# Elu and log decay written with fewer VectorE and GpSimd operations, more ScalarE ones, and a new order of the work

### What does this kernel compute?

```python
def _attn_ref(q, k, v, a_re, a_im):            # (4, 8, 768, 48)
    mag = np.sqrt(a_re * a_re + a_im * a_im)
    scale = np.minimum(mag, 0.999) / (mag + 1e-06)
    a_re_n, a_im_n = (a_re * scale, a_im * scale)
    for t in range(S):                         # complex state S, decayed and added to at each step
        new_re = ar * S_re - ai * S_im
        new_im = ar * S_im + ai * S_re
        kv = np.einsum('bhd,bhe->bhde', k[:, :, t], v[:, :, t])
        S_re, S_im = (new_re + kv, new_im)
        y[:, :, t] = np.einsum('bhd,bhde->bhe', q[:, :, t], S_re)
    return y

def _moe_ref(x, w_in, w_out):                  # x (3072, 384), d_ff 2048
    h = x @ w_in
    g = np.where(h > 0.0, h, 1.0 * (np.exp(np.minimum(h, 0.0)) - 1.0))
    return g @ w_out

def _moe2_ref(x, w1, w2, w3, w_out):           # d_ff 768
    h = np.maximum(np.maximum(x @ w1, x @ w2), x @ w3)
    return h @ w_out
```

### Which lines change?

Elu: ScalarE took exp(h), VectorE min(., 1) - 1 and then max(h, 0) + that. Now ScalarE takes relu(-h) and exp of minus that, and VectorE takes max(exp - 1, h) in one operation. Log decay: VectorE clamped the logarithm and halved it, GpSimd subtracted ln(1 + eps/magnitude). Now all is kept doubled: ScalarE squares 1 + eps/magnitude before its logarithm, VectorE clamps and subtracts in one operation, and the exponentials behind it are scaled by 0.5. The positions of many operations are set anew in all three tables and for the weights; the core of that is shown.

```diff
     AT = {
-        ... "clamp": -15, "log_decay": -15, "decayed_a": -10, "rotate_q_b": 2, "rotate_k_b": 6,
-        "inc_b": 14, "state_add_b": 14, "store_q_b": 8,
+        ... "log_decay": -15, "decayed_a": -9, "rotate_q_b": 1, "rotate_k_b": 5,
+        "inc_b": 15, "state_add_b": 15, "store_q_b": 6,
     AT_FIRST = {
-        "inverse": -21, "clamp": -23, "log_decay": -20, "signed": -20, "arctan": -20, "angle": -17, "scan_lam": -20, "center": -18,
-        "ends": -15, "rotate_q_a": -13, "rotate_q_b": -10, "state_decay": -8, "s_b": 9, "kr_b": 12, "masked_a": 5, "masked_b": 8,
-        "y_a": 5, "y_b": 12, "inc_a": 7, "inc_b": 12, "load_qt_a": -14, "load_kt_a": -10, "store_q_b": -11, "store_k_b": -12,
-        "load_ends": -12, "tile": 5, "negative": -20, "small": -21,
+        "inverse": -19, "log_decay": -23, "signed": -18, "arctan": -19, "angle": -16, "scan_lam": -21, "center": -21,
+        "ends": -14, "rotate_q_a": -14, "rotate_q_b": -11, "state_decay": -7, "s_b": 8, "kr_b": 11, "masked_a": 4, "masked_b": 7,
+        "y_a": 4, "y_b": 11, "inc_a": 6, "inc_b": 11, "load_qt_a": -11, "load_kt_a": -12, "store_q_b": -13, "store_k_b": -11,
+        "load_ends": -6, "tile": 4, "negative": -19, "small": -22,
     AT_SECOND = {
-        "inverse": -34, "clamp": -31, "log_decay": -29, "tangent": -34, "rotate_q_b": -5, "load_v": -4, "store_q_b": -2, "tile": 17,
+        "inverse": -30, "log_decay": -31, "tangent": -28, "rotate_q_b": -2, "load_v": -2, "store_q_b": 1, "tile": 14,
     SPLIT = {
-        "w_in_high": (-4, 3, 10, 21), "w_in_low": (9, 14, 15, 27), "w_out_low": (-7, 2, 13, 28), "w_load": (-23, -4, 4, 5),
+        "w_in_high": (-4, 5, 11, 20), "w_in_low": (1, 14, 15, 26), "w_out_low": (-6, 2, 13, 28), "w_load": (-23, -7, 4, 5),
 ...
-            def log_decay(u):                       # GpSimd
-                pool.wait_ge(clp, u + 1)
-                pool.wait_ge(ln2, u + 1)
-                tt(g.t3, g.t3, g.t1, ALU.subtract).then_inc(lam, 1)
 ...
             def small(u):                           # ScalarE
                 func(g.t1, g.t3, ACT.Exp, scale=-0.5).then_inc(rmag, 1)
                 act.wait_ge(rmag, u + 1)
-                func(g.t1, g.t1, ACT.Ln, scale=EPS, bias=1.0).then_inc(ln2, 1)
+                func(g.t1, g.t1, ACT.Square, scale=EPS, bias=1.0).then_inc(onesq, 1)
+                act.wait_ge(onesq, u + 1)
+                func(g.t1, g.t1, ACT.Ln).then_inc(ln2, 1)
 ...
-                func(g.cs, g.t1, ACT.Exp)
-                func(g.sn, g.t1, ACT.Exp, scale=-1.0).then_inc(dec, 1)
+                func(g.cs, g.t1, ACT.Exp, scale=0.5)
+                func(g.sn, g.t1, ACT.Exp, scale=-0.5).then_inc(dec, 1)
 ...
             def exp_g(g):                           # ScalarE
-                func(ge[:, g % 2, :], bank[g % 2][:, :], ACT.Exp).then_inc(exd, 1)
+                func(ge[:, g % 2, :], bank[g % 2][:, :], ACT.Relu, scale=-1.0).then_inc(below, 1)
+                act.wait_ge(below, g + 1)
+                func(ge[:, g % 2, :], ge[:, g % 2, :], ACT.Exp, scale=-1.0).then_inc(exd, 1)
 ...
-            def clamp(u):                           # VectorE
-                dve.wait_ge(rmag, u + 1)
-                ts(g.t3, g.t3, 2.0 * LN_CLAMP, ALU.min, 0.5, ALU.mult).then_inc(clp, 1)
+            def log_decay(u):                       # VectorE
+                dve.wait_ge(ln2, u + 1)
+                stt(g.t3, g.t3, 2.0 * LN_CLAMP, g.t1, ALU.min, ALU.subtract).then_inc(lam, 1)
 ...
             def elu_g(g):                           # VectorE
                 dve.wait_ge(exd, g + 1)
-                ts(ge[:, g % 2, :], ge[:, g % 2, :], 1.0, ALU.min, 1.0, ALU.subtract).then_inc(em1, 1)
-                dve.wait_ge(em1, g + 1)
-                stt(ge[:, g % 2, :], bank[g % 2][:, :], 0.0, ge[:, g % 2, :], ALU.max, ALU.add).then_inc(elu, 1)
+                stt(ge[:, g % 2, :], ge[:, g % 2, :], 1.0, bank[g % 2][:, :], ALU.subtract, ALU.max).then_inc(elu, 1)
```

More of the change, by code:

```diff
@@ L55, in build @@
     AT = {
[L56 to L61, removed]
+        "square": -21, "square_im": -21, "squared": -20, "root": -17, "denominator": -17, "inverse": -13, "log_decay": -15,
+        "signed": -8, "tangent": -11, "arctan": -9, "angle": -8, "scan_lam": -10, "center": -10, "exps": -7, "ends": -5,
+        "scan_phi": -7, "reduced": -6, "decayed_a": -9, "decayed_b": -8, "sines": -4, "rotate_q_a": -4, "rotate_k_a": -2,
+        "rotate_q_b": 1, "rotate_k_b": 5, "state_decay": 3, "s_a": 6, "s_b": 10, "kr_a": 7, "kr_b": 11, "masked_a": 6,
+        "masked_b": 10, "kr_evac_a": 6, "kr_evac_b": 11, "state_decayed_a": 6, "state_decayed_b": 8, "y_a": 8, "y_b": 11,
+        "inc_a": 10, "inc_b": 15, "state_add_a": 10, "state_add_b": 15, "x_high_a": 9, "x_low_a": 9, "x_high_b": 12,
         "x_low_b": 12, "load_a": -22, "load_q": -7, "load_k": -7, "load_v": 7, "store_q_a": -3, "load_qt_a": -1,
-        "store_k_a": -2, "load_kt_a": 6, "store_q_b": 8, "load_qt_b": 8, "store_k_b": 8, "load_kt_b": 8, "store_ends": -6,
+        "store_k_a": -2, "load_kt_a": 6, "store_q_b": 6, "load_qt_b": 8, "store_k_b": 8, "load_kt_b": 8, "store_ends": -6,
         "load_ends": -4, "tile": 13, "negative": -13, "small": -15,
@@ L67, in build @@
     AT_FIRST = {
[L68 to L76, removed]
+        "square": -26, "square_im": -25, "squared": -36, "root": -24, "denominator": -29, "inverse": -19, "log_decay": -23,
@@ new lines, in build @@
+        "signed": -18, "tangent": -21, "arctan": -19, "angle": -16, "scan_lam": -21, "center": -21, "exps": -16, "ends": -14,
+        "scan_phi": -16, "reduced": -16, "decayed_a": -17, "decayed_b": -15, "sines": -15, "rotate_q_a": -14, "rotate_k_a": -12,
+        "rotate_q_b": -11, "rotate_k_b": -10, "state_decay": -7, "s_a": 0, "s_b": 8, "kr_a": 3, "kr_b": 11, "masked_a": 4,
+        "masked_b": 7, "kr_evac_a": 5, "kr_evac_b": 9, "state_decayed_a": -16, "state_decayed_b": -6, "y_a": 4, "y_b": 11,
@@ L77, in build @@
+        "inc_a": 6, "inc_b": 11, "state_add_a": 5, "state_add_b": 12, "x_high_a": 6, "x_low_a": 5, "x_high_b": 10,
+        "x_low_b": 12, "load_a": -33, "load_q": -28, "load_k": -28, "load_v": -26, "store_q_a": -15, "load_qt_a": -11,
+        "store_k_a": -15, "load_kt_a": -12, "store_q_b": -13, "load_qt_b": -7, "store_k_b": -11, "load_kt_b": -4,
+        "store_ends": -15, "load_ends": -6, "tile": 4, "negative": -19, "small": -22,
     }
     AT_SECOND = {
-        "square": -39, "square_im": -37, "squared": -38, "root": -34, "denominator": -34, "inverse": -34, "clamp": -31,
@@ L81, in build @@
[L81 to L85, removed]
@@ L86, in build @@
-        "x_low_a": 3, "x_high_b": 11, "x_low_b": 11, "load_a": -45, "load_q": -41, "load_k": -43, "load_v": -4,
-        "store_q_a": -12, "load_qt_a": -3, "store_k_a": -9, "load_kt_a": -3, "store_q_b": -2, "load_qt_b": 5, "store_k_b": 0,
-        "load_kt_b": 5, "store_ends": -23, "load_ends": -19, "tile": 17, "negative": -33, "small": -32,
+        "square": -39, "square_im": -37, "squared": -39, "root": -35, "denominator": -34, "inverse": -30, "log_decay": -31,
+        "signed": -27, "tangent": -28, "arctan": -29, "angle": -22, "scan_lam": -28, "center": -26, "exps": -27, "ends": -26,
@@ new lines, in build @@
+        "scan_phi": -22, "reduced": -22, "decayed_a": -28, "decayed_b": -14, "sines": -16, "rotate_q_a": -13, "rotate_k_a": -10,
+        "rotate_q_b": -2, "rotate_k_b": -7, "state_decay": 8, "s_a": 1, "s_b": 6, "kr_a": 3, "kr_b": 8, "masked_a": 0,
+        "masked_b": 7, "kr_evac_a": 3, "kr_evac_b": 8, "state_decayed_a": 4, "state_decayed_b": 5, "y_a": 3, "y_b": 10,
+        "inc_a": 3, "inc_b": 11, "state_add_a": 3, "state_add_b": 12, "x_high_a": 3, "x_low_a": 3, "x_high_b": 11,
+        "x_low_b": 11, "load_a": -45, "load_q": -41, "load_k": -43, "load_v": -2, "store_q_a": -13, "load_qt_a": -3,
@@ L89, in build @@
+        "store_k_a": -9, "load_kt_a": -3, "store_q_b": 1, "load_qt_b": 5, "store_k_b": 2, "load_kt_b": 5, "store_ends": -23,
+        "load_ends": -19, "tile": 14, "negative": -33, "small": -32,
     }
@@ L91, in build @@
     SPLIT = {
-        "w_in_high": (-4, 3, 10, 21), "w_out_high": (-14, 8, 16, 25), "w_in_low": (9, 14, 15, 27), "w_out_low": (-7, 2, 13, 28),
-        "w_load": (-23, -4, 4, 5),
+        "w_in_high": (-4, 5, 11, 20), "w_out_high": (-14, 8, 16, 25), "w_in_low": (1, 14, 15, 26), "w_out_low": (-6, 2, 13, 28),
+        "w_load": (-23, -7, 4, 5),
     }
@@ L223, in build @@
         ln1, ln2, den = sem("ln_magnitude_squared"), sem("ln_one_and_eps_by_magnitude"), sem("denominator")
-        rmag = sem("one_by_magnitude")
+        rmag, onesq = sem("one_by_magnitude"), sem("one_and_eps_by_magnitude_squared")
         lnd, inv = sem("ln_denominator"), sem("inverse")
-        clp, lam, tan, atn = sem("clamped"), sem("log_decay"), sem("half_tangent"), sem("half_angle")
+        lam, tan, atn = sem("twice_log_decay"), sem("half_tangent"), sem("half_angle")
         phi0, phi = sem("angle_here"), sem("angle")
```

(15 more changed lines are left out.)

### What does the profiler show before the change?

The page is one execution under the profiler, slowest core; times in us unless marked ns, Lnnn a source line. Parts: engine busy times, 40 slices in busy tenths (PEclk is TensorE's granted clock), DMA queues, the critical chain, the costliest instruction groups (busy, mean ns, idle before and its releaser), DMA issues.

```text
span 930.9 us, 14390 instructions
## 1 busy us (share of the span) xinstructions
PE 847.4 (91%) x5692; PEld 734.5 (79%) x5692; DVE 517.6 (56%) x702; ACT 419.5 (45%) x613; POOL 373.0 (40%) x272
## 2 busy tenths in 40 slices
PE   0067789899999999999999999999999999999997
PEld 0067789888888888888878888878888989898987
DVE  4858887788797878787878643553212121212020
ACT  6745746466666666666575423432121121112121
POOL 3544654444545454636454522465222131303120
PEclk9997898899999999999999999999999999999999
DMA  5396143435252625262524326003010102000000
GB/s 223 88 281 195 35 123 105 139 104 176 84 167 60 202 64 182 63 205 61 174 78 147 107 59 247 1 1 119 1 69 0 68 1 69 1 35 1 35 0 35
DMA packets 70723, 88.45 MB, mean 95 GB/s; under 512 B 15360, under 2 KB 55296, under 8 KB 70144
## 3 DMA queue, kind: packets, MB, share of 16 engines
q1 hardware_dynamic: 70656, 87.53, 30.1%
HBM read 59.13 MB, written 28.39 MB: 94 GB/s over the span
## 4 chain that ended last, share of the span: by engine, by line
PE 74%; issue 9%; DVE 7%; POOL 5%; ACT 3%; DMA 1%; POOLq 0%; SPq 0%; DVEq 0%; ACTq 0%
PE bank L1123 73%; POOL t L514 1%; DVE ge L862 1%; DVE t L868 1%; ACT t L633 1%; DVE t L862 1%; PE bank L1138 1%; POOL gl L517 1%; DVE qp L868 1%; POOL hl L517 1%; DVE ge L865 1%; POOL wol L517 1%; POOL qd L514 1%; POOL kd L514 1%; DVE kp L868 0%
## 5 line engine op out<-in xcount | busy, mean ns | idle before, releaser
L517 POOL TENSOR_TENSOR gl<-ge,gh 128x512 fp32r<-128x512 f32 x96 | 131.1, 1366 | 146.1 <-ACT gh L633 146.1
L868 DVE TENSOR_TENSOR hm<-bank,hm 128x512 f32<-128x512 f32 x72 | 49.8, 692 | 226.6 <-PE bank L1123 224.7
L1123 PE MATMUL bank<-xh,wih 128*128 128x512 f32 (+1 forms) x336 | 126.9, 378 | 9.7 <-DVE xl L868 9.7
L517 POOL TENSOR_TENSOR hl<-hm,hh 128x512 fp32r<-128x512 f32 x36 | 46.5, 1292 | 205.8 <-ACT hh L633 205.8
L1123 PE MATMUL bank<-gh,woh 128*128 128x512 f32 (+1 forms) x336 | 124.2, 370 | 5.2 <-POOL gl L517 4.8
L1123 PE MATMUL bank<-xh,wal 128*128 128x512 f32 x324 | 126.2, 389 | 0.0
L1123 PE MATMUL bank<-xl,wah 128*128 128x512 f32 x324 | 126.2, 389 | 0.0
L1123 PE MATMUL bank<-xh,wah 128*128 128x512 f32 x324 | 126.1, 389 | 0.0
L1123 PE MATMUL bank<-xh,wil 128*128 128x512 f32 (+1 forms) x336 | 122.2, 364 | 0.0
L1123 PE MATMUL bank<-xl,wih 128*128 128x512 f32 (+1 forms) x336 | 122.0, 363 | 0.0
L1123 PE MATMUL bank<-gl,woh 128*128 128x512 f32 (+1 forms) x336 | 121.6, 362 | 0.0
(11 more groups left out here) (83 smaller groups left out, 1681.8 us busy)
## 6 DMA issues: line engine op xcount, KB each, us to landing
q_cols<-qp SPq DMA_DIRECT2D x24, 384.0 KB, 2.8
k_cols<-kp SPq DMA_DIRECT2D x24, 384.0 KB, 3.0
qt<-q_cols SPq DMA_DIRECT2D x24, 384.0 KB, 3.7
kt<-k_cols SPq DMA_DIRECT2D x24, 384.0 KB, 3.9
vv<-in_v SPq DMA_DIRECT2D x12, 448.0 KB, 5.5
ar<-in_a_re SPq DMA_DIRECT2D x12, 384.0 KB, 3.6
ai<-in_a_im SPq DMA_DIRECT2D x12, 384.0 KB, 4.2
qd<-in_q SPq DMA_DIRECT2D x12, 384.0 KB, 4.2
```

What stands on the lines that cost most here:

```text
L517: return nc.gpsimd.tensor_tensor(dst, whole, high.bitcast(f32), ALU.subtract)
L868: return nc.vector.tensor_tensor(dst, a, b, op)
L1123: return nc.tensor.matmul(dst, lhsT, rhs, start=start, stop=stop)
```

### What were the times without the change?

| what | value |
|---|---|
| time before | 930.88 us, median of 3 (930.5 to 932.2) |
| profiled execution, its own time | 932.65 us |
| its span | 930.9 us |
| PE busy | 847.4 us (91%), 5692 matmuls |
| DVE busy | 517.6 us (56%), 702 instructions |
| ACT busy | 419.5 us (45%), 613 instructions |
| POOL busy | 373.0 us (40%), 272 instructions |
| mean granted clock | 0.981 |

### What was expected?

TensorE was taken to set the end, with time to win only in the first 200 us; 2 us, perhaps 1 or 2 more, 2 to 3 and about 1 made about 6 us: 925 us, between 918 and 932.

### Faster or slower?

New time over old: 0.9899, so faster.

The changed kernel takes 922.62 us (median of 4, 919.69 to 923.18) against 931.52 us (median of 4, 930.5 to 932.2): ratio 0.9899, 95% interval 0.9875 to 0.9923, so 9 us or 1.0% faster. A second series gave 922.78 us and 0.9907 (0.9892 to 0.9923). The profiled execution took 923.18 us, its span is 921.4 us.

What follows compares the result with a forecast made beforehand.

Steps and rivals of the forecast that it cites:

- the first chain: Before TensorE's first k columns: clamp and difference become one VectorE operation behind one more on ScalarE; 2 us off 48.4 us.
- short waits: TensorE's 23 us of short waits, among them xl, sc and gl, in the first 200 us: 2 to 3 us off.
- TensorE sets the end: From 200 us on TensorE is 98% busy or more, hiding Elu's cost; the time to win lies in the first 200 us.
- work moves from the fuller list to the emptier one: From 100 to 200 us VectorE is busy 84.20 us, ScalarE 57.71; 96 operations leave VectorE, about as many reach ScalarE.
- ScalarE becoming the late engine: While attention and first layer overlap, ScalarE's list becomes late; with new waits, 937 us; slower was given 0.15.
- new waits through the new order: New positions open TensorE waits followed by the lower clock; two of 3 us give 937 us; slower was given 0.15.
- How VectorE's operations cost: The 96 Elu operations taken from VectorE: 0.43 us each in the median, up to 3.18 us when held up.
- The term of the clock: Where a short wait goes in the first 200 us, TensorE regains time at the higher clock: about 1 us.
- The new positions: New order of stores and loads might bring k's columns sooner: 1 or 2 us more off the 48.4 us wait.

### Why was the prediction right in direction and range, and which of its terms were off?

The kernel became 9 us faster, 922.6 against 931.5 us; 925 was forecast, 918 to 932, a gain of 6 us. The main cause of the outcome is VectorE's load: the new Elu takes one of its two operations from VectorE's list while attention and first layer overlap. With the new Elu alone, in the old order and with the old log decay, the kernel took 924.4 us against 931.2, 7 us of the 9; with the old Elu put back into the changed kernel it took 935.4, nearly 13 us more. The forecast sum, terms of 6 to 8 us taken at 6, came near in part by luck: it booked most of the gain on the first chain and on short waits, and did not price the Elu's share as such.

- **That TensorE sets the end and only the first 200 us have something to give** was right. Following VectorE's last Elu operation of each group through both kernels, the changed one is 1.0 us behind at group 7 (133 us), 8.4 us ahead at group 15 (186 us) and 9.8 us ahead at the last group (613 us). So 9.4 us came between 130 and 195 us and 1.4 us in the 430 us behind. That what the Elu costs behind 200 us is hidden holds for this change and not in general: when the first operation of the old Elu was made 0.26 us longer in the median, the last group came 13.1 us later, and only 2.5 us of that were there at group 15.
- **That work moves from the fuller list to the emptier one and that ScalarE can bear it** was right. VectorE's busy time fell by 78 us, ScalarE's rose by 68, and TensorE's waits show ScalarE with one of 2.6 us. The rival, ScalarE becoming the late engine (937 us), did not come about; its other half, new waits through the new order, came in one place (9.5 us for the mask in place of 5.6, ahead of the first group) and was made up for later.
- **How VectorE's operations cost** was seen too small: the argument priced the Elu operation that goes at 0.43 us with some held up. Between 80 and 200 us its mean in the kernel before was 1.09 us; at 134 us it took 3.18 us beside a GpSimd operation, and TensorE waited for the mask that stood behind it in VectorE's list. Standing still is not all of it: when the operation was 0.26 us longer in the median over the 96 groups, with its mean between 80 and 200 us unchanged, the kernel before became 14 us slower, GpSimd being held longer too (11.3 us). How the cost divides between standing still, length and GpSimd's time stays open.
- **The term of the clock was too small**: 1 us was put in for time at the higher clock regained. The granted clock between 100 and 200 us was 0.90 before and 0.97 after. Busy time times the missing clock there is 8.7 us before, 1.4 us with the new Elu alone and 2.7 us in the changed kernel. By this estimate some 6 us of that stretch's gain is TensorE working at 2.4 rather than 1.2 GHz, more than the 5.2 us of idle that went. This is read from rows; no run changed the clock there by itself.
- **The term of the short waits** was 2 to 3 us; those on VectorE's xl, on the mask, on GpSimd's gl and on the state went from 24.6 to 15.2 us, while new ones on ScalarE's kr and VectorE's Elu came to 4.4. The net is 5.0 us in that profile and nothing in a second one of the changed kernel (20.2 and 4.4 us), in which TensorE worked faster ahead of the waits between 60 and 80 us and so waited longer. The size of this term therefore stays open; in both profiles the idle time between 100 and 200 us fell by 5.2 us.
- **The term of the first chain, 2 us off the first wait and 1 or 2 more**, had the right size for the first matmul (48.4 to 46.2 us) and the wrong place in the sum. The 2.2 us were gone before the first group: TensorE waited 9.5 us for the mask in place of 5.6, and the first group came 1.8 us later than before. Nor does the new form shorten the chain by itself: alone, in the old order, it put the first matmul at 49.7 us and left the time unchanged (932.1 against 931.2 us). In the new order it did bring the 2 us (46.2 us, against 48.1 with the old log decay put back). When idle work let the first scores run in 2.05 us in place of 3.75, nothing behind them moved by more than 0.15 us.
- **The new positions** were given no more than 1 or 2 us. They are worth 8 us for the kernel that has both new forms (922.6 against 930.5 us in the old order), and cost 3 to 4 us for the one that has neither (935.0 against 931.2), for the one with the new Elu alone (928.2 against 924.4) and for the one with the new log decay alone (935.4 against 932.1). The log decay cost 6 us beside the new Elu in the old order (930.5 against 924.4) and gained 5.6 in the new (922.6 against 928.2). So the forecast sum came near for a reason that it did not state: the Elu gave 7 us, and log decay and order together about 2, which is not clear of noise.

What makes one order fit one set of forms is not shown operation by operation. A single small edit gives an idea of its size: with one 6-column copy replaced by a 6-column subtraction ahead of its neighbour the first group came 1.9 us sooner and the kernel took 926.3 us, 3.5 us above the changed one.

### What carries over to other kernels?

Price an operation on a busy helper engine by its mean in the stretch that matters, not by its median over the kernel, and look at what stands behind it in that engine's list: in the rows here TensorE's waits were followed by stretches at the lower clock, and where TensorE sets the pace both are paid. A shorter first chain is worth what reaches the first stage that keeps TensorE busy; follow one event of each group through both kernels before booking it. Where the lists are ordered by hand, a form and its order are one change: measured apart, both the log decay and the order here looked useless or harmful, each cost the new Elu 4 to 6 us when it came alone, and together they cost it nothing. And before a difference between the waits of two profiles is explained, the same kernel should be profiled twice: here the waits for one tile were 10.0 and 14.1 us.

### What did the runs show of the hardware that was not expected?

- Operations of VectorE with both inputs in SBUF stood still beside GpSimd's (692 ns in the median, up to 2326), as did those with one input (428, up to 3180) and a copy of 128x6 (0.84 to 3.3 us). The form with one input in a bank took 691 to 694 ns in all 96 cases. Replacing the copy near 48 us only handed the standing still to the next operation, 4.15 us in place of 1.63.
- The granted clock reads 1.00 at the start of a trace, where TensorE has had nothing to do, and can go on reading so when its matmuls are slow. The changed kernel's stretch from 60 to 70 us, and then its score matmuls from TensorE's timeline:

```profile
60.00:70.00 10.00, 9.85 (x73) 8.83 (x74) 5.33 (x8) 4.04 (x6) 3.44 (x1) 1.00 0.96 334
```

```profile
65.37 3.75 PE L1118 MATMUL bank<-qt,kt 96*128 96x128 f32 x16
96.38 1.95 PE L1118 MATMUL bank<-qt,kt 96*128 96x128 f32 x16
```

The same 16 take 3.75 us with 1.00 in the column, and 1.95 us later. In a second execution of the same kernel, the scores at this place took 2.02 us with 0.80 in the column: which level a short stretch gets can differ between executions of one kernel. The Trainium skill warns that the trace's clock events can't be relied on one by one (TensorE: Matmul & The Clock Gate, Seeing it yourself); the duration of a repeated matmul told the level here.
- Idle work of 88 recorded matmuls up to 58.7 us did not keep the higher clock up to the scores at 65 us, which took 3.75 us; 1.6 us of waiting lay between, from 58.7 to 60.3 us. And a matmul of 128x128 in float32 stands as two records: 60 issued were 120 records and 15.8 us.
